# A spectral filter's three stages put into one block, two batches at a time

### What is the reference?

```python
X = np.fft.rfft(x, axis=1)
F = (filt_r + 1j * filt_i)[None, :, :]
Y = X * F
y = np.fft.irfft(Y, n=x.shape[1], axis=1)
...
    x = attn_out.reshape(B * S, D)
    x = _moe_ref(x=x, **moe_kwargs)
    return _moe2_ref(x=x, **moe2_kwargs)
```

### What was edited?

One block, `spectral_filter`, takes the place of the three stages and of `prepare_gate`. It works on two batches at a time, so every group and row comes twice, at half the width. The order on every engine is fixed in the program: the columns of the first half; then the rows of the first half, with the columns of the second half between them; then the rows of the second half, with the first half's token groups between them from the fifth row on; then the remaining token groups. The scratch tensors have a half as their first dimension. The matrices `c1` and `c4` are loaded whole, once. The filter is loaded into 64 partitions, in four chunks, and VectorE copies it to the other 64. The constants of `greedy_owner` and `slot_table` (class `Fixed`) and those of `prepare_gate` are loaded by GpSimd and made in the first part of this block, and the later blocks use them from there.

```diff
+LOTS_ALL = LOTS + 1
+HB = B // 2
+HD = HB * D
+CHUNKS = 4
+INVERSE_FROM = 4
+FILTER_AFTER = 6
...
+def spectral_filter(nc, ins, small, z, u, y, lg, ident_sb, fixed, route, gate_w):
+
+    XR, ZR = 3, 2
+    GROUPS, ROWS = 2 * NG, 2 * NK1
...
+    def columns_in(k):
+
+        if k < 0:
+            return range(NG, NG + LOT)
+        start, stop = (min(NG + LOT + n + n // 5, GROUPS) for n in (k, k + 1))
+        return range(start, stop)
+
+    def inverse_in(k):
+
+        return (k - INVERSE_FROM,) if k >= INVERSE_FROM else ()
...
+        xt = [sb(f"xt{s}", [XP, HB, LOT, D]) for s in range(XR)]
+        zt = [sb(f"zt{s}", [ZP, LOT, HD]) for s in range(ZR)]
+        zr = [sb(f"zr{s}", [P, HD]) for s in range(XR)]
+        tt = [sb(f"tt{s}", [P, 2, HD]) for s in range(2)]
+        ur = [sb(f"ur{s}", [P, HD]) for s in range(2)]
+        uc = [sb(f"uc{s}", [ZP, LOT, HD]) for s in range(XR)]
+        yt = [sb(f"yt{s}", [XP, HB, LOT, D]) for s in range(2)]
...
+        pair_ps = [ps(f"group{s}", [P, HD]) for s in range(2)]
+        psf, psb = [ps(f"psf{s}", [P, HD]) for s in range(2)], [ps(f"psb{s}", [P, HD]) for s in range(2)]
+        psT, psl = ps("psT", [P, 2 * HB, P]), ps("psl", [P, 2, HB, E])
...
+        @block.gpsimd
+        def _(pool):
+            for dst, src in small:
+                pool.dma_start(dst[:, :], ins[src]).then_inc(small_in, 16)
+            pool.dma_start(emb[:, :], ins["moe2_expert_emb"]).then_inc(emb_in, 16)
+            fixed.loads(pool, ins)
...
+            pool.wait_ge(column_product, FILTER_AFTER)
+            pool.dma_start(mt[:, :, :], ins["mats"]).then_inc(mats_in, 16)
+            half = NR // 2
+            for chunk in range(CHUNKS):
+                ks = slice(chunk * KC, (chunk + 1) * KC)
+                for c, f in enumerate((ins["filt_r"], ins["filt_i"])):
...
+                    pool.dma_start(filt[c][0:half, ks, :], low[:, ks, :]).then_inc(filt_in[chunk], 16)
+                    pool.dma_start(filt[c][half:NR, ks, :], high).then_inc(filt_in[chunk], 16)
+            pool.dma_start(c4[:, :, :], ins["c4"]).then_inc(c4_in, 16)
...
+        @block.sync
+        def _(sp):
+            def load_x(L):
+                if L >= 2 * LOTS_ALL:
+                    return
+                (q_n, g_n), s = lot_shape(L), L % XR
+                b = L // LOTS_ALL * HB
+                if L >= XR:
+                    sp.wait_ge(column_product, lot_end(L - XR))
+                for q in range(q_n):
+                    first = first_residue(L, q)
+                    sp.dma_start(xt[s][q * NJ:(q + 1) * NJ, :, 0:g_n, :], x_v[:, b:b + HB, first:first + g_n, :]).then_inc(x_in[s], 16)
+
+            def store_z(L):
+                (q_n, g_n), s = lot_shape(L), L % ZR
+                sp.wait_ge(column_rows, lot_end(L))
+                for q in range(q_n):
+                    first = first_residue(L, q)
+                    sp.dma_start(z[L // LOTS_ALL][:, first:first + g_n, :], zt[s][q * NC:(q + 1) * NC, 0:g_n, :]).then_inc(z_out[s], 16)
...
+            def z_complete(h):
+
+                for L in (LOTS_ALL * (h + 1) - 2, LOTS_ALL * (h + 1) - 1):
+                    sp.wait_ge(z_out[L % ZR], 16 * lot_dmas(L, ZR))
+
+            def load_row(i):
+                if i >= ROWS:
+                    return
+                h, k = divmod(i, NK1)
+                if k == 0:
+                    z_complete(h)
+                if i >= XR:
+                    sp.wait_ge(spectrum, i + 1 - XR)
+                sp.dma_start(zr[i % XR][:, :], z_v[h][k, :, :]).then_inc(z_in[i % XR], 16)
+
+            def store_row(i):
+                h, k = divmod(i, NK1)
+                sp.wait_ge(copied, i + 1)
+                sp.dma_start(u_v[h][k, :, :], ur[i % 2][:, :]).then_inc(u_out[i % 2], 16)
+
...
+            def store_y(L):
+                (q_n, g_n), s = lot_shape(L), L % 2
+                b = L // LOTS_ALL * HB
+                sp.wait_ge(token_rows, lot_end(L))
...
+            def finished_columns(q):
+                if lot_ends(q):
+                    L, _ = lot_of(q)
+                    store_z(L)
+                    load_x(L + XR)
+
+            def finished_tokens(q):
+                if lot_ends(q):
+                    L, _ = lot_of(q)
+                    store_y(L)
+                    load_u(L + XR)
+
+            sp.dma_start(c1[:, 0:LOT, :], ins["c1"][:, 0:LOT, :]).then_inc(c1_in[0], 16)
+            load_x(0)
+            sp.dma_start(c1[:, LOT:NG, :], ins["c1"][:, LOT:NG, :]).then_inc(c1_in[1], 16)
+            for L in range(1, XR):
+                load_x(L)
+            for q in range(NG):
+                finished_columns(q)
+            for i in range(XR - 1):
+                load_row(i)
+            for q in columns_in(-1):
+                finished_columns(q)
+            for k in range(NK1):
+                load_row(k + XR - 1)
+                for q in columns_in(k - 1) if k else ():
+                    finished_columns(q)
+                if k:
+                    store_row(k - 1)
+            for k in range(NK1):
+                load_row(NK1 + k + XR - 1)
+                if k == INVERSE_FROM // 2:
+                    for L in range(XR):
+                        load_u(L)
+                for q in inverse_in(k - 1):
+                    finished_tokens(q)
+                store_row(NK1 + k - 1)
+            for q in inverse_in(NK1 - 1):
+                finished_tokens(q)
+            store_row(ROWS - 1)
+            for q in range(NK1 - INVERSE_FROM, GROUPS):
+                finished_tokens(q)
+            for L in (2 * LOTS_ALL - 2, 2 * LOTS_ALL - 1):
+                sp.wait_ge(y_out[L % 2], 16 * lot_dmas(L, 2))
...
+        @block.tensor
+        def _(pe):
+            def columns(q):
+                (L, l), w, s = lot_of(q), width(q), q % 2
+                if q == 0:
+                    pe.wait_ge(c1_in[0], 16)
+                if q == LOT:
+                    pe.wait_ge(c1_in[1], 16)
+                if l == 0:
+                    pe.wait_ge(x_in[L % XR], 16 * lot_dmas(L, XR))
+                if q >= 2:
+                    pe.wait_ge(column_rows, q - 1)
+                nc.tensor.matmul(pair_ps[s][0:w * NC, :], c1[0:w * NJ, q % NG, 0:w * NC],
+                                 xt[L % XR][0:w * NJ, :, l, :], start=True, stop=True).then_inc(column_product, 1)
+
+            def forward(i):
+                if i >= ROWS:
+                    return
+                pe.wait_ge(z_in[i % XR], 16 * (i // XR + 1))
+                if i >= 2:
+                    pe.wait_ge(filtered, i - 1)
+                nc.tensor.matmul(psf[i % 2][:, :], mt[:, 0, :], zr[i % XR][:, :], start=True, stop=True).then_inc(spectrum, 1)
+
+            def backward(i):
+                pe.wait_ge(filtered, i + 1)
+                if i >= 2:
+                    pe.wait_ge(copied, i - 1)
+                for c in range(2):
+                    last = nc.tensor.matmul(psb[i % 2][:, :], mt[:, 1 + c, :], tt[i % 2][:, c, :], start=(c == 0), stop=(c == 1))
+                last.then_inc(inverse, 1)
+
+            def product_of(q):
+                if q >= GROUPS:
+                    return
+                (L, l), w, s = lot_of(q), width(q), q % 2
+                if q == 0:
+                    pe.wait_ge(c4_in, 16)
+                    pe.wait_ge(column_rows, GROUPS)
+                if l == 0:
+                    pe.wait_ge(u_in[L % XR], 16 * lot_dmas(L, XR))
+                if q >= 2:
+                    pe.wait_ge(token_rows, q - 1)
+                nc.tensor.matmul(pair_ps[s][0:w * NJ, :], c4[0:w * NC, q % NG, 0:w * NJ],
+                                 uc[L % XR][0:w * NC, l, :], start=True, stop=True).then_inc(token_product, 1)
...
+            def tokens(q):
+                product_of(q)
+                score(q - 2)
+                turn(q - 1)
+
+            for q in range(NG):
+                columns(q)
...
+            pe.wait_ge(route_in, 16 * 5)
+            for q in columns_in(-1):
+                columns(q)
+            pe.wait_ge(mats_in, 16)
+            forward(0)
+            for i in range(ROWS):
+                forward(i + 1)
+                backward(i)
+                if i < NK1:
+                    for q in columns_in(i):
+                        columns(q)
+                else:
+                    for q in inverse_in(i - NK1):
+                        tokens(q)
+            for q in range(NK1 - INVERSE_FROM, GROUPS + 2):
+                tokens(q)
+
+        @block.scalar
+        def _(act):
+            def columns(q):
+                (L, l), w, s = lot_of(q), width(q), q % 2
+                if l == 0 and L >= ZR:
+                    act.wait_ge(z_out[L % ZR], 16 * lot_dmas(L - ZR, ZR))
+                act.wait_ge(column_product, q + 1)
+                nc.scalar.copy(zt[L % ZR][0:w * NC, l, :], pair_ps[s][0:w * NC, :]).then_inc(column_rows, 1)
+
+            def row(i):
+                act.wait_ge(inverse, i + 1)
+                if i >= 2:
```

(189 more changed lines are left out.)

387 lines of the change are left out of this document (161 added, 226 removed).

### What did one profiled run look like?

The page is one execution under the profiler, slowest core; times in us unless marked ns, Lnnn a source line. Parts: engine busy times, 40 slices in busy tenths (PEclk is TensorE's granted clock), DMA queues, the critical chain, the costliest instruction groups (busy, mean ns, idle before and its releaser), DMA issues. The chain is left out here.

```text
span 1908.9 us, 35980 instructions
## 1 busy us (share of the span) xinstructions
PE 1424.3 (75%) x11222; PEld 1156.4 (61%) x11223; DVE 1100.7 (58%) x2832; ACT 645.7 (34%) x961; POOL 329.6 (17%) x404
## 2 busy tenths in 40 slices
PE   1659969724333343466999999999289999999997
PEld 0223337513333233465888888888279999999996
DVE  0113413256677787594666777776565665666663
ACT  0101112155411011002555555555344444444442
POOL 1000000000000000003344444443212222222222
PEclk8779989755555555557999999999699999999999
DMA  9755557488622212002111222232511111111110
GB/s 182 229 197 176 186 158 237 136 290 287 219 88 66 88 66 88 24 1 77 34 46 47 68 87 87 88 87 82 149 42 49 51 50 45 45 50 46 45 45 4
DMA packets 91721, 192.88 MB, mean 101 GB/s; under 512 B 10469, under 2 KB 59642, under 8 KB 89844
## 3 DMA queue, kind: packets, MB, share of 16 engines
q1 hardware_dynamic: 76356, 146.98, 24.6%
q0 software_dynamic: 15296, 45.00, 7.7%
HBM read 138.02 MB, written 56.28 MB: 102 GB/s over the span
## 5 line engine op out<-in xcount | busy, mean ns | idle before, releaser
L1360 PE MATMUL two_psy<-down_high,two_hT 128*128 x1472 | 360.1, 273 | 1.2 <-DVE two_hT L1503 1.2
L1343 PE MATMUL two_psh<-two_xT,up_high 128*128 128x256 f16 x1472 | 358.9, 274 | 0.9 <-DVE two_xT L1512 0.9
L1360 PE MATMUL one_psy<-down_high,one_hT 128*128 (+1 forms) x1280 | 317.1, 276 | 1.0 <-DVE one_hT L1503 1.0
L1343 PE MATMUL one_psh<-one_xT,up_high 128*128 128x256 f16 x1280 | 314.2, 274 | 0.8 <-DVE one_xT L1512 0.8
L1343 PE MATMUL two_psh<-two_xT,up_low 128*128 128x256 f16 x736 | 201.3, 274 | 0.0
L1360 PE MATMUL two_psy<-down_low,two_hT 128*128 x736 | 200.7, 273 | 0.0
L622 PE MATMUL greedy_psx<-greedy_reached,greedy_best_open 128*88 128x77 bf16 (+1 forms) x672 | 67.6, 272 | 165.6 <-DVE greedy_reached L697 165.6
L1360 PE MATMUL one_psy<-down_low,one_hT 128*128 (+1 forms) x640 | 176.7, 276 | 0.0
L1343 PE MATMUL one_psh<-one_xT,up_low 128*128 128x256 f16 x640 | 175.3, 274 | 0.0
L622 PEld LDWEIGHTS greedy_psx<-greedy_reached,greedy_best_open 128*88 128x88 bf16 x672 | 55.6, 187 | 173.0 <-DVE greedy_reached L697 173.0
L1503 DVE TENSOR_TENSOR two_hT<-two_hid,two_hT 128x1024 f16<-128x1024 f32 x92 | 112.4, 1221 | 82.9 <-ACT two_hT L1407 82.9
(11 more groups left out here) (269 smaller groups left out, 2611.9 us busy)
## 6 DMA issues: line engine op xcount, KB each, us to landing
stage<-in_moe_w SPq DMA_DIRECT2D x64, 1024.0 KB, 5.4
two_xg<-x_scratch SPq DMA_DIRECT2D x46, 265.0 KB, 2.8
zr<-z_scratch SPq DMA_DIRECT2D x20, 512.0 KB, 3.9
u_scratch<-ut SPq DMA_DIRECT2D x20, 512.0 KB, 2.9
z_scratch<-zt SPq DMA_DIRECT2D x21, 480.0 KB
uc<-u_scratch SPq DMA_DIRECT2D x21, 480.0 KB
xt<-in_x SPq DMA_DIRECT2D x21, 468.0 KB
y_scratch<-yt SPq DMA_DIRECT2D x21, 468.0 KB
```

Source lines behind the costliest of these rows:

```text
L1343: last = nc.tensor.matmul(psh[:, j, :], weights.up[a][:, bass.ds(e, 1), k * F + j * P:k * F + (j + 1) * P].rearrange("p o f -> p (o f)"), ...
L1360: last = nc.tensor.matmul(psy[:, q, 0:W], hT[s][:, a, j, q * P:(q + 1) * P], weights.down[b][:, bass.ds(e, 1), j, 0:W], start=(j == 0 and ...
```

### How long did it take before?

| what | us |
|---|---|
| median of 3 timed runs | 1902.02 (1901.57 to 1906.11) |
| the profiled execution, its own time | 1910.7 |
| span in its profile | 1908.9 |
| TensorE busy in the span (share) | 1424.3 (75%) |
| VectorE busy | 1100.7 (58%) |
| ScalarE busy | 645.7 (34%) |
| first instruction of `prepare_gate` | 371.0 |
| first instruction of the assignment proper | 387.95 |

### Did it help?

Run time went up by 1.7%.

The changed kernel takes 1934.54 us (median of 4 runs, 1930.98 to 1936.86) against 1901.8 us for the kernel before: a ratio of 1.0167, with a 95% interval of 1.0151 to 1.0184. It is slower, where 1,842 us had been forecast. The profiled execution took 1935.0 us, its span is 1932.9 us, 24.0 more than before; the medians lie 33 apart, since the profiled execution of the kernel before (1910.7 us) was 9 above its median.

The account below looks back on a forecast made before the run. TensorE was taken as the transform's main limit, DMA leading in the columns stage, neither filling the time. Savings of 41 us in the transform, some 15 in preparation and 4 in loads, together 60, gave 1,842 us, range 1,795 to 1,882.

Parts of the forecast that it names:

- first 22 column groups, to the first row's product: Start of the new block: the first 22 column groups alone, taken as half of the old 130 us stage, 65 us.
- first half's rows beside columns: Second part of the block: 20 half rows (54 us of TensorE) with columns (27), 81, taken as 95 us for imperfect interlocking.
- second half's rows beside token groups: Third part of the block: 20 half rows (54 us) and 16 of 44 token groups (36) make 90, taken as 100 us.
- the last 28 token groups: End of the block: 64 us of token groups, taken as 70 because the old stage already ran TensorE without a gap.
- end of the transform: Sum of the block's four parts: 330 us against 371 before, 41 us less.
- behind the transform, against the kernel before: After the transform: 19 us saved, some 15 from the preparation and 4 from the slot table's own loads.
- The overlap itself: In the transform: TensorE and DMA, used one after the other by the old stages, would be laid beside each other.
- The preparation: Between the transform's end and the first routing step: 17 us before, of which some 15 would go.
- The strongest way to slower: In the transform: latencies set each row, 40 half rows at 6.2 us (248), kernel 1,952 us; slower had chance 0.06.

### Why was the prediction wrong?

**The main cause.** The change is slower because TensorE runs the end of the transform at half its clock. From 309.14 us to the end of the block at 401 us the granted clock is 0.50 (1.2 GHz), with TensorE busy 90.49 of 91.86 us: a half token group takes 3.97 us where the groups just before took 2.18. The clock falls 2.4 us after the start of the one narrow group (40 x 39 numbers) that the division into two halves has put into the middle of the stream; in the kernel before it stands at the end of the stage. With that group alone computed at full width, the clock stayed at 1.00, the 22 groups behind it took 52.7 us instead of 91.6, and the kernel 1891.88 us, 0.9931 of the kernel before (interval 0.9907 to 0.9954), where the change is at 1.0167. So the low clock is worth about 39 us, more than the whole loss of 33 us. (The two profiled transforms end 44 us apart; the other 5 us arose before that group, where the two programs are alike, and are not explained.) Of the 92 us between the forecast of 1,842 and the result it is less than half: without it the kernel is still above the upper end of the range, 1,882. The rest is in the terms below.

**Why the clock falls.** In every trace it fell 2 to 5 us after a narrow token group that began at 1.00, also at the end of the stage, where little work is left. But that is not the only occasion, and not a certain one. In the kernel before it fell near 316 us at a wait for a load, and with that kernel's half products put apart by the scores it fell four times in full groups. And of eight executions with the narrow group in the middle and the order of the change (four of the change itself, four with the routing constants made later), one took 1891.33 us at a mean clock of 0.829, where the other seven have 0.805 to 0.810 and 1926.90 to 1936.86 us. There is no trace of it; whether the clock did not fall there or soon came back is open.

**Why the clock stays low.** The order of the instructions has a part in it. In the change each product of a half group (1.92 us at 1.2 GHz) is followed by eight small scoring products (1.59 us) and four transposes (1.02 us). With the narrow group left in place, and the same products, scores and transposes done for two groups at a time, the clock came back within about 15 us of its fall: with the two products together the kernel took 1898.99 us, with the two products apart but the transposes between them and both scores behind, 1896.19 us. From the first product of the last 28 groups to their end it is 105.0 us in the change, 66.3 with the wide group, 70.7 and 71.0 with these two orders. In the kernel before, whose two half products stand together, the clock fell near 316 us and was back by 319.5, when 16 scores took 1.71 us as usual:

```profile
316.03 3.67 PE L430 MATMUL psy<-uc,ci 120*117 120x512 f32 x4 [1.06 <-DMA ci<-in_c]
319.53 1.71 PE L457 MATMUL psl<-wg,yT 128*117 128x8 f32 x16
```

What these orders share, and the change lacks, is a longer stretch of products and transposes between one set of scores and the next. That this stretch is the reason is argued, not shown: one was enough in the kernel before, and in the two other orders the second one brought the clock back.

**Busy is not enough.** The Trainium skill's page "TensorE: Matmul & The Clock Gate", in Part 1 on the HAM clock gate, says that the clock has these two levels and that activity of TensorE releases the higher one; the rows agree on the levels (0.50 and 1.00, 1.92 and 1.02 us for one product). In "Why this matters for your kernels" the Trainium skill's page advises to keep TensorE busy without a break in order to get the higher one. Here TensorE was busy 90.49 of 91.86 us and stayed at the lower, so being busy in the profile is not enough; the measurement decides.

The sum, term by term (us, from the traces):

| term | forecast | measured |
|---|---|---|
| first 22 column groups, to the first row's product | 65 | 84 |
| first half's rows beside columns | 95 | 94 |
| second half's rows beside token groups | 100 | 114 |
| the last 28 token groups | 70 | 109 |
| end of the transform | 330 | 401 |
| behind the transform, against the kernel before | -19 | -6 |

Measured values are from the two profiled executions, whose spans differ by 24.0 us: 30 more to the end of the transform, 6 less behind it. In the forecast's working the DMA engines' sum is 232 us, not 233, and TensorE's unused share 29%, not a third; neither enters the time.

**The last part, mis-sized by 39.** The forecast took the rate of the old third stage, 2.3 us for half a group, for the new stream and allowed 70 us, because "this stage already ran TensorE without a gap". The rate held a condition that was not seen: the clock, 0.98 in the stretch of the old stage that was looked at and 0.50 now. With the narrow group made wide, this part, counted as in the table from the last row's product, runs from 286.5 to 356.6 us: 70 us. So the rate was right and the clock was the error.

**The first part, mis-sized by 19.** Half of an old stage of 130 us was taken, as if all its traffic halved. It did not. The filter did halve, from 5.2 to 2.6 MB. But by the loads issued up to there, 2.9 MB of the second half's `x` come ahead, the third stage's matrix `c4` (1.2 MB) is loaded here, the matrix `c1` (1.2 MB) serves both halves and comes whole, and the first rows of `z` are read back (1.0 MB). The DMA engines moved 224 GB/s x 84.24 us = 18.9 MB there, where half of 211 GB/s x 130 us is 13.7 MB; their share was 0.81, as before (0.79). No run took this part by itself.

**The overlap itself came near the forecast** in the second part (94 against 95), in part by luck: TensorE was busy for 75 us there instead of 81, and idle for 19 instead of 14. The third part took 14 more than forecast: TensorE was busy for 94 us instead of 90 and idle for 20, in five waits ahead of row products, three for ScalarE's copy of a row result (10.0, 3.0 and 1.8 us) and two for the load of a row (2.5 and 2.6). Ahead of each of the five, ScalarE had waited 6.3 to 11.4 us for the store of an earlier row result, so the stores are the likely cause; ahead of the longest wait, near 192 us, nine loads for the token groups had been issued 6 us before. No run took this part by itself.

**The preparation was not on the path with its full length.** The forecast counted 15 of the 17 us between the transform and the first routing step, and 4 for the slot table's loads. The preparation did go: the first routing step now begins 0.6 us after the transform's end. But the path behind the transform goes through the scan of the expert weights, not through the routing constants; before the change already VectorE waited 5.2 us for it, two rounds later, and now it waits 19.5. The scan's first load came 9.6 us after the transform's end before (380.59 against 371.0) and 0.3 us after it now: 9.3 gained. The scan took 126.1 us before and 133.4 now: 7.3 lost; all runs of the changed transform show 132 to 136, and why is open. The rest of the span gained 4.0. With the constants made four times over at the start of the assignment the kernel was not longer than the change (1926.90 to 1933.26 us at the same low clock), and VectorE's wait for the scan sank from 19.5 to 4.6 us.

**The strongest way to slower** was named as latency: whole rows' 6.2 us for each half row, 1,952 us. The time was near, the mechanism was not: the first 20 half rows, with their columns, took 94 us, 4.7 each.

### What carries over to other kernels?

A rate read from a stage where TensorE is full holds only with that stage's granted clock, so when a change splits or reorders the stream, look at PEclk beside the busy share, and look for odd small pieces that move from the end into the middle. Where products alternate with many small ones, doing two groups of each kind at a time, or padding an odd group to full width, can be worth far more than the work it adds (here 34 to 39 us). Before counting a preparation as saved time, find which wait ends last behind it: here it was the scan of the weights, and what was taken out of the way mostly lengthened the wait for it.

### What did the hardware show that was not expected?

TensorE stayed at 1.2 GHz for 92 us while it was busy for 90.49 of 91.86 us, at 3.97 us a group instead of 2.18, and went on so to the end of the block. The fall came 2.4 us after one narrow group among full ones had begun, with no idle time in TensorE; with that group computed at full width the clock stayed at 1.00 from 309 us until the last narrow group came, about 349 us. In one of eight executions with the narrow group in place the long stretch did not come about (1891.33 us, mean clock 0.829), so one execution of such a kernel says little about the next.
